# Local and pooled attention in 64x64 parts of the array, by halves of the tokens and by heads

### What does this kernel compute?

```python
# q, k, v: (4, 8, 576, 64), factor = 4
q_d = q.reshape(B, H, 144, 4, D).mean(axis=3)      # k_d and v_d likewise
out_d = sm_attn(q_d, k_d, v_d)                     # softmax(q_d k_d^T / 8) v_d
out_up = np.repeat(out_d, factor, axis=2)
mask = np.abs(pos[:, None] - pos[None, :]) < factor
scores = np.where(mask, scale * np.matmul(q, k.transpose(0, 1, 3, 2)), -1e9)
out_local = np.matmul(softmax(scores), v)
x = (out_up + out_local), as (2304 tokens, 512)
x = (sigmoid(x @ w_gate) * (x @ w_val)) @ w_out    # 512 -> 1536 -> 512
out = soft mixture of 8 experts with 32 slots over x (phi, w1, w2)
```

### What was edited?

The tokens are split into two halves of 288. A query tile is now 58 tokens against 64 keys (5 tiles per half, ten in all, where there were nine of 64 against 70), and the scores of half w and head h go to the rows of head h and the columns w^h of the array, so that four matmuls of 64x64 follow one another in four different parts of the array, in two banks. The pooled scores have four tiles of 36 queries in two banks (Sd0, Sd1) instead of three of 48 in one. The local P v product likewise uses four parts. The transposes of q and k take 48 rows each from either half of the partitions (12 for q and 12 for k, were 6 and 6); those of the local softmax take two halves at once (64 rows by 128 columns, 10, were 18); those of the pooled softmax are 16 (were 12). The product PVd keeps its count and shape. Units that are worked side by side are pairs in `SECOND`: both banks must be free before the first of their matmuls. Up to five units may stand at one place between two gate or val products (was four). The diff is cut to its core; evacuations by ScalarE and VectorE follow the new shapes, with the same number of passes save that exp of the pooled scores has four instead of three, their maximum two instead of one, and the two small copies of the last local tile are gone.

```diff
-UNITS = ("Q0", "Q1", "K0", "K1", "S0", "S1", "Sd", "PdT0", "PdT1", "PVd", "PT0", "PT1", "PV0", "PV1",
+UNITS = ("Q0", "Q1", "K0", "K1", "S0", "S1", "Sd0", "Sd1", "PdT0", "PdT1", "PVd", "PT0", "PT1", "PV0", "PV1",
          "WT", "GP", "GS", "TR", "LG", "LS", "ELT", "SL")
 
-PARTS = {"Q": ("Q0", "Q1", "pool_Q"), "K": ("K0", "K1", "pool_K"), "PT": ("PT0", "PT1"), "PdT": ("PdT0", "PdT1")}
-SECOND = {"PT0": "PT1", "PdT0": "PdT1"}
+PARTS = {"Sd": ("Sd0", "Sd1"), "Q": ("Q0", "Q1", "pool_Q"), "K": ("K0", "K1", "pool_K"), "PT": ("PT0", "PT1"), "PdT": ("PdT0", "PdT1")}
+SECOND = {"Q0": "Q1", "K0": "K1", "S0": "S1", "Sd0": "Sd1", "PT0": "PT1", "PdT0": "PdT1", "PV0": "PV1"}
...
-        return "PT0" not in others and len(own) + len(others) <= 4
+        return "PT0" not in others and len(own) + len(others) <= 5
...
-    TT = 96
-    NT = S // TT
-    QT = 64
-    NQ = S // QT
-    KW = QT + 6
+    HALF = S // 2
+    TT = 48
+    NT = HALF // TT
+    KW = D
+    QT = KW - 6
+    NA = -(-HALF // QT)
+    NQ = 2 * NA
     POOL = 4
     SD = S // POOL
-    DQ = 48
+    DQ = 36
     ND = SD // DQ
     DK = 72
-    TOKEN_TILES = ((0, 4), (4, NT))
-    PT_LAST = NQ - 1
-    PV_TILES = ((0, 6), (6, NQ))
     HEADS = (slice(0, D), slice(D, P))
...
+    def tokens_of(w, a):
+        return HALF * w + QT * a, min(QT, HALF - QT * a)
+
+    def query_start(w, a):
+        return min(tokens_of(w, a)[0], S - KW)
+
+    def key_start(w, a):
+        return min(max(tokens_of(w, a)[0] - 3, 0), S - KW)
...
-                sp.dma_start(dst[:, :, h, :], src[b][2 * p + h].rearrange("(t p) d -> p t d", p=TT)).then_inc(s, 16)
+            for w, rows in enumerate(HEADS):
+                for h in range(2):
+                    sp.dma_start(dst[rows.start:rows.start + TT, :, h, :],
+                                 src[b][2 * p + h][HALF * w:HALF * (w + 1), :].rearrange("(t p) d -> p t d", p=TT)).then_inc(s, 16)
...
+            for w, rows in enumerate(HEADS):
+                lone = w * (NA - 1)
+                first = key_start(w, lone)
+                sp.dma_start(vloc[rows, lone, :, :], mid[:, first:first + KW, :].rearrange("h r d -> r h d")).then_inc(v_in, 16)
+                for h in range(2):
+                    windows = bass.AP(v.tensor, v.offset + ((b * H + 2 * p + h) * S + key_start(w, 1 - w)) * D,
+                                      [[D, KW], [QT * D, NA - 1], [1, D]])
+                    sp.dma_start(vloc[rows, 1 - w:NA - w, h, :], windows).then_inc(v_in, 16)
...
             elif name == "exd":
-                ub, free = banks[at["Sd", arg][1]], bank_free[at["Sd", arg][1]]
-                act.wait_ge(maxd_done, arg + 1)
-                for t in range(ND):
-                    last = nc.scalar.activation(probd[:, t, :], ub[:, t * SD:(t + 1) * SD], ACT.Exp,
-                                                bias=negd[:, t:t + 1], accum_out=smd[:, t:t + 1])
-                last.then_inc(free, 1)
+                for w in range(2):
+                    i = at[f"Sd{w}", arg][1]
+                    act.wait_ge(maxd_done, 2 * arg + w + 1)
+                    for a in range(ND // 2):
+                        t = ND // 2 * w + a
+                        last = nc.scalar.activation(probd[:, t, :], banks[i][:, a * SD:(a + 1) * SD], ACT.Exp,
+                                                    bias=negd[:, t:t + 1], accum_out=smd[:, t:t + 1])
+                    last.then_inc(bank_free[i], 1)
...
             if name in ("Q0", "Q1", "K0", "K1"):
-                u = int(name[1])
                 tok, arrived = (qtok, q_in) if name[0] == "Q" else (ktok, k_in)
-                if u == 0:
-                    pe.wait_ge(arrived, 32 * (arg + 1))
-                t0, t1 = TOKEN_TILES[u]
-                for t in range(t0, t1):
-                    last = nc.tensor.transpose(ub[:, (t - t0) * TT:(t - t0 + 1) * TT],
-                                               tok[:, t, :, :].rearrange("p h d -> p (h d)"), ident[0:TT, 0:TT])
-                last.then_inc(unit_ready, 1)
+                pe.wait_ge(arrived, 16 * QK_DMAS * (arg + 1))
+                for t in range(NT):
+                    last = [nc.tensor.transpose(b[:, t * TT:(t + 1) * TT],
+                                                tok[rows.start:rows.start + TT, t, :, :].rearrange("p h d -> p (h d)"),
+                                                ident[rows.start:rows.start + TT, rows.start:rows.start + TT])
+                            for b, rows in zip(both, HEADS)]
+                for done in last:
+                    done.then_inc(unit_ready, 1)
             elif name in ("S0", "S1"):
-                t0, t1 = ((0, 5), (5, NQ))[int(name[1])]
-                for t in range(t0, t1):
-                    for rows in HEADS:
-                        last = mm(ub[rows, (t - t0) * KW:(t - t0 + 1) * KW], qT[rows, t * QT:(t + 1) * QT],
-                                  kT[rows, key_start(t):key_start(t) + KW], start=True, stop=True)
-                last.then_inc(unit_ready, 1)
-            elif name == "Sd":
+                for a in range(NA):
+                    last = []
+                    for w in range(2):
+                        for h, rows in enumerate(HEADS):
+                            q0, k0 = query_start(w, a), key_start(w, a)
+                            done = mm(both[w][HEADS[w ^ h], a * KW:(a + 1) * KW], qT[rows, q0:q0 + KW], kT[rows, k0:k0 + KW],
+                                      start=True, stop=True)
+                        last.append(done)
+                for done in last:
+                    done.then_inc(unit_ready, 1)
+            elif name == "Sd0":
                 pe.wait_ge(q_pooled, arg + 1)
                 pe.wait_ge(k_pooled, arg + 1)
-                for t in range(ND):
-                    for rows in HEADS:
-                        last = mm(ub[rows, t * SD:(t + 1) * SD], qd[rows, t * DQ:t * DQ + D], kd[rows, :],
-                                  start=True, stop=True)
-                last.then_inc(unit_ready, 1)
+                for a in range(ND // 2):
+                    last = []
+                    for w in range(2):
+                        for h, rows in enumerate(HEADS):
+                            q0 = (ND // 2 * w + a) * DQ
+                            done = mm(both[w][HEADS[w ^ h], a * SD:(a + 1) * SD], qd[rows, q0:q0 + D], kd[rows, :],
+                                      start=True, stop=True)
+                        last.append(done)
+                for done in last:
+                    done.then_inc(unit_ready, 1)
             elif name == "PdT0":
                 pe.wait_ge(normd_done, arg + 1)
                 for c in range(2):
                     for t in range(ND):
                         j = c * ND + t
-                        for b, rows in zip(both, HEADS):
-                            own = slice(rows.start, rows.start + DQ)
-                            nc.tensor.transpose(b[0:DK, j * DQ:(j + 1) * DQ], probd[own, t, c * DK:(c + 1) * DK], ident[own, own])
-
-                pe.wait_ge(norm_done, arg + 1)
-                last = [nc.tensor.transpose(b[0:KW, 2 * ND * DQ:2 * ND * DQ + QT], prob[rows, arg % 2, PT_LAST, :],
-                                            ident[rows, rows]) for b, rows in zip(both, HEADS)]
+                        last = [nc.tensor.transpose(b[0:DK, j * DQ:(j + 1) * DQ], probd[own, t, c * DK:(c + 1) * DK], ident[own, own])
+                                for b, own in zip(both, (slice(rows.start, rows.start + DQ) for rows in HEADS))]
                 for done in last:
                     done.then_inc(unit_ready, 1)
             elif name == "PVd":
                 pe.wait_ge(vd_done, arg + 1)
                 for c in range(2):
                     for h, rows in enumerate(HEADS):
-                        last = mm(ub[rows, 0:SD], vd[:, c, h, :], probdT[:, c, :, h * DQ:(h + 1) * DQ],
-                                  start=c == 0, stop=c == 1)
+                        own = probdT[:, c, :, :, :].rearrange("p w s n -> p (w s) n")[:, h:4 - h:3 - 2 * h, :]
+                        last = mm(ub[rows, 0:SD], vd[:, c, h, :], own, start=c == 0, stop=c == 1)
                 last.then_inc(unit_ready, 1)
             elif name == "PT0":
                 pe.wait_ge(norm_done, arg + 1)
-                for t in range(PT_LAST):
-                    last = [nc.tensor.transpose(b[0:KW, t * QT:(t + 1) * QT], prob[rows, arg % 2, t, :], ident[rows, rows])
+                for a in range(NA):
+                    last = [nc.tensor.transpose(b[:, a * KW:(a + 1) * KW],
+                                                prob[rows, arg % 2, 2 * a:2 * a + 2, :].rearrange("p w n -> p (w n)"), ident[rows, rows])
                             for b, rows in zip(both, HEADS)]
                 for done in last:
                     done.then_inc(unit_ready, 1)
             elif name in ("PV0", "PV1"):
-                t0, t1 = PV_TILES[int(name[2])]
-                if t0 == 0:
```

(104 more changed lines are left out.)

1 line of the change is left out of this document (removed).

### What does the profiler show before the change?

One profiled execution on the slowest core, in us unless ns is written; L12 is line 12 of the kernel. 1 busy time (PEld: TensorE's weight loads), 2 busy tenths in 40 slices (PEclk: granted clock), 3 DMA queues, 4 the chain that ended last, 5 costly groups with the idle time before them and its releaser, 6 DMA issues.

```text
span 571.0 us, 11792 instructions
## 1 busy us (share of the span) xinstructions
PE 536.3 (94%) x4770; PEld 410.2 (72%) x4770; DVE 228.3 (40%) x484; ACT 196.3 (34%) x530; POOL 105.7 (19%) x171
## 2 busy tenths in 40 slices
PE   6797697999999999999999999999999999999983
PEld 5676575887788778778776877787787778864432
DVE  2656675544356253545153525462213221140103
ACT  3636555334343432433333324232223121240012
POOL 8625503222122114211211220300000000000000
PEclk9759889999999999999999999999999999999997
DMA  9875781221122012202210211004403247599948
GB/s 179 218 178 147 201 237 43 67 64 41 25 63 65 22 50 52 71 4 63 53 34 22 65 24 42 21 5 140 156 0 127 95 188 282 216 399 395 400 186 331
DMA packets 86709, 71.00 MB, mean 124 GB/s; under 512 B 61312, under 2 KB 65920, under 8 KB 86656
## 3 DMA queue, kind: packets, MB, share of 16 engines
q1 hardware_dynamic: 86656, 70.25, 39.8%
HBM read 65.52 MB, written 4.72 MB: 123 GB/s over the span
## 4 chain that ended last, share of the span: by engine, by line
PE 85%; DVE 4%; ACT 3%; POOL 3%; issue 3%; POOLq 0%; ACTq 0%; DVEq 0%
PE gateb L1015 26%; PE valb L1015 25%; PE unitb L1025 4%; PE unitb L923 3%; PE unitb L1115 3%; PE gateb L1134 2%; PE unitb L968 2%; PE unitb L1039 2%; PE unitb L1064 2%; PE unitb L916 2%; PE unitb L958 1%; PE unitb L952 1%; PE unitb L931 1%; DVE w_hl L818 1%; DVE outs L1183 1%
## 5 line engine op out<-in xcount | busy, mean ns | idle before, releaser
L1015 PE MATMUL gateb<-w_hl,xhl 128*128 128x512 f32 x648 | 164.1, 403 | 0.8 <-ACT xhl L637 0.8
L1015 PE MATMUL valb<-w_hl,xhl 128*128 128x512 f32 x648 | 162.4, 399 | 0.0
L1015 PEld LDWEIGHTS gateb<-w_hl,xhl 128*128 128x128 f32 x648 | 120.0, 190 | 30.5 <-issue 5.3
L1015 PEld LDWEIGHTS valb<-w_hl,xhl 128*128 128x128 f32 x648 | 118.7, 188 | 25.3 <-issue 1.4
L830 DVE SCALAR_TENSOR_TENSOR hid<-hid,valb 128x512 f32<-128x512 f32 x54 | 37.0, 686 | 121.4 <-PE valb L1015 121.3
L709 ACT ACTIVATE hid<-gateb 128x512 f32<-128x512 f32 x54 | 32.2, 597 | 153.1 <-PE gateb L1015 153.1
L626 POOL TENSOR_TENSOR vd<-v 72x256 f32<-72x256 f32 x16 | 12.6, 787 | 120.4 <-PE unitb L952 101.0
L1025 PE MATMUL unitb<-ident,hid 128*128 128x128 f32 x216 | 32.1, 272 | 2.5 <-DVE hid L830 2.5
L1025 PEld LDWEIGHTS unitb<-ident,hid 128*128 128x128 f32 x216 | 26.4, 140 | 10.0 <-issue 3.7
L637 ACT ACTIVATE hT<-unitb 128x512 f32<-128x512 f32 x54 | 31.8, 592 | 2.1 <-PE unitb L1025 2.1
L618 POOL TENSOR_TENSOR qd<-qT 128x144 f32<-128x144 f32 x16 | 8.1, 504 | 116.0 <-ACT qT L637 115.9
(11 more groups left out here) (176 smaller groups left out, 664.1 us busy)
## 6 DMA issues: line engine op xcount, KB each, us to landing
ew_low<-in_moe_w_dram SPq DMA_DIRECT2D x19, 1024.0 KB, 11.7
ew_high<-in_moe_w_dram SPq DMA_DIRECT2D x13, 1024.0 KB, 7.3
qtok<-in_q_dram SPq DMA_DIRECT2D x32, 144.0 KB, 2.6
ktok<-in_k_dram SPq DMA_DIRECT2D x32, 144.0 KB, 2.9
v<-in_v_dram SPq DMA_DIRECT2D x32, 144.0 KB
out_dram<-outs SPq DMA_DIRECT2D x18, 256.0 KB, 3.0
vloc<-in_v_dram SPq DMA_DIRECT2D x32, 112.0 KB
xraw<-in_moe_w_out_dram SPq DMA_DIRECT2D x12, 256.0 KB, 4.3
```

Source lines behind the costliest of these rows:

```text
L1015: last = mm(bank[:, :], xhl[:, i % NX, x, kk, :], w_hl[:, c, m, w, kk, :], start=j == 0, stop=j == len(order) - 1)
```

### What were the times without the change?

| | |
|---|---|
| time, median of 3 (lowest to highest) | 567.19 us (566.98 to 571.05) |
| span of the profiled execution | 571.0 us |
| PE busy | 536.3 us, 94%, 4770 matmuls |
| PE weight loads busy | 410.2 us |
| DVE busy | 228.3 us, 40% |
| ACT busy | 196.3 us, 34% |
| POOL busy | 105.7 us, 19% |
| chain that ended last | PE 85%, DVE 4%, ACT 3%, POOL 3%, issue 3% |
| DMA | 71.0 MB, 86,656 packets by the core's queue |

### What was expected?

The prediction took TensorE, busy in all 70 us from 200 to 270 us, to set the end in the main part. It summed 567.2 - 16 (main part) - 2 (opening part) + 3 (new waits) to about 552 us, range 539 to 564.

### Did it help?

Run time went up by 1.6%.

The kernel after takes 576.75 us (median of 4, 574.47 to 577.99) against 567.09 us before: ratio 1.0163, 95% interval 1.0114 to 1.0213. The change made it slower.

What follows compares the result with a forecast made beforehand.

Steps and rivals of the forecast that it cites:

- this part about as long as before: Opening part: TensorE busy 37.59 of 45 us and waiting for evacuations; four pairs give perhaps 2 us.
- Cheaper products in the main part: Main part, TensorE: units over four array parts save 1.2 to 1.5 us per pair, 14 to 18 us over twelve pairs.
- Local scores: Main part, TensorE: 40 matmuls at 22 ns take 0.88 us instead of 1.25, a gain of 0.37 us per pair.
- P v: Main part, TensorE: 40 matmuls at 22 ns take 0.88 us instead of 1.05, a gain of 0.17 us per pair.
- the assumed floor of 22 ns: TensorE: shortest matmul spacing seen, from the pooled transposes (0.26 us for 12); nothing showed matmuls or weight loads starting faster.
- the q and k transposes: Main part, TensorE: 0.50 us each before, a gain of 0.3 us per pair for q and k.
- The softmax transposes: Main part, TensorE: 0.57 and 0.26 us before, a gain of 0.2 us per pair.
- the pooled scores: Main part, TensorE: 0.73 us before, a gain of 0.2 us per pair.
- New waits of 2 to 3 us: Whole kernel: holding two banks, five units on four banks and paired units needing both banks free cost 2 to 3 us.
- five units on four banks: Five units may share four banks at one place; one of the causes of 2 to 3 us of new waits.
- The rival forecast of the prediction: TensorE: successive weight loads eat the parts' savings, bank waits of 0.4 us per pair add about 6: 573 us; slower, 0.06.

### Why was the prediction wrong?

**What made the kernel slower is its opening part.** The forecast was 552 us; it came to 576.75 against 567.09. TensorE waits there, in four places, 11.6 us in all, for exponentials whose results it does not need but whose bank it does, and the first loads of v come later behind four more load instructions per pair. In the profiled executions the first gate product starts at 80.85 us instead of 70.91, and from there to the end the span is 6.6 us shorter (493.5 against 500.1 us). Taken with the medians, the opening part lost about 9.7 + 6.6 = 16 us; the prediction had this part about as long as before (2 us gained, 2 to 3 us of waits in both parts together). Two edits that touch almost only this part, the second bank of the pooled scores at a fixed place and the loads and transposes of q and k put back, gave 15.7 us back.

**Cheaper products in the main part: right, but overrated.** The prediction took 1.2 to 1.5 us per pair and 14 to 18 us in all. From the same place in both programs to the end of the token phase (95.69 to 509.49 us before, 105.62 to 512.93 us after) TensorE is busy 411.86 and 402.09 us: 9.8 us less, of which new waits take back 3.3. Local scores gained more than thought (0.51 us per pair, not 0.37) and P v too (0.32, not 0.17), because the matmuls ran one every 18 ns (0.74 us for 40) and the assumed floor of 22 ns did not exist. With the same matmuls ordered over two parts of the array at a time the kernel took 6.8 to 7.9 us more. But the q and k transposes, taken for a gain of 0.3 us, gained nothing: 12 of 48 rows take 0.50 us, as 6 of 96 rows did. The softmax transposes, taken for 0.2 us, gained about 0.1 (0.57 to 0.46 us, 0.26 to 0.29). And the pooled scores, taken for 0.2 us, gained that in four pairs of the main part and nothing in six (0.72 us, where they took 0.73): put back alone, they left the fastest kernel at 558.7 us against 557.2, within the intervals.

**New waits of 2 to 3 us: the step that failed.** The prediction named the second bank of the pooled scores and five units on four banks, but set one small price for both parts and credited the opening part with 2 us. In the main part the waits were near the forecast: TensorE's idle time there rose from 1.9 to 5.2 us. They come from the fifth unit and not from the bank: going back to at most four units at one place gave 3.3 us of main part in a kernel otherwise the same, and the pooled scores in one bank again gave none. In the opening part the bank cost far more. There a pair's units form one dependent sequence with few large products between them, and the second bank comes round in the rotation while ScalarE still has to copy q and k and then take the exponentials. P v, which needs none of that result, waited for its bank 2.4, 3.7 and 3.2 us, and the local scores once 2.3. Giving that bank a fixed place alone brought 576.75 to 569.99 us; taking the exponentials before the copies, with the banks as they were, brought it to 572.2 us.

**A cost the prediction left out: the number of load instructions.** The loads of q and k went from four to eight per pair, with the same bytes. One load of q takes 0.46 to 0.47 us of the issuing queue whether it carries 144 or 72 KB, and the load of v behind them was issued 6.1 instead of 3.2 us after its turn began. Undoing this part alone, loads and transposes, gave 571.66 us. That more instructions are enough, without the transposes, was shown twice: the kernel before with each of these loads merely split in two went from 568.05 to 574.14 us, and the fastest kernel below with the same split from 557.24 to 563.47 us (6.2 us by the medians, 3.8 by the ratios to the kernel before on either chip).

**Clock.** It costs time, but it is not the main cause. The opening part ran at a low granted clock in many stretches (0.69 and 0.59 between 40 and 80 us after, 0.94 and 0.74 before). The 40 matmuls of P v that took 0.73 us in the main part at 1.00 took 1.33 us at 49 us, at 0.50. In the kernel before nearly all of the spread goes with the clock: of 25 executions on one chip those at a mean clock of 0.988 took 564.6 to 565.3 us, those at 0.967 took 572.3 to 572.8. But with only the bank set apart the profiled execution had a lower mean clock than that of the kernel after (0.945 against 0.960) and took 6.4 us less, and of its ten executions the three at 0.978 took 569.2 to 570.2 us and the seven at 0.936 to 0.969 took 568.2 to 571.7. The split loads are less clear: they lowered the clock too, and at like clock 2 of their 6.1 us are left in the kernel before. Whether the later loads cost the rest through the clock, or only together with it, was not isolated.

**Bounds.** The rival forecast of the prediction, weight loads that follow one another and eat up the gain, is refuted for the scores and P v, whose time fell. That its 573 us lie near the measured time is luck: the main part did get faster, and the waits that cost most lay in the opening part. For the transposes of q and k it is open what ate the gain. Twelve with 48 rows took as long as six with 96 (0.50 us), each with 128 columns of weights. The Trainium skill, TensorE: Matmul & The Clock Gate, section LDWEIGHTS, says that the load of weights takes a time that goes with the columns and not the rows; the recorded loads agree as to the rows, 138 ns with 48 and 141 ns with 96 (means, main part). But if such loads one after another had set the pace, twice as many with as many columns each would have taken twice as long, and they did not. What stayed the same is the sum of the moving columns (those that stream through the array), 12 x 48 and 6 x 96; no run here tells more.

The parts of the change that pay, kept with the pooled bank set apart, the q and k loads and transposes as before and at most four units at one place, make a kernel of 557.24 us (0.9817 of before, interval 0.9758 to 0.9877). Of these gains the four-part order of scores and P v carries 6.8 to 7.9 us.

### What carries over to other kernels?

Price a new hold on a buffer in every stage by itself: the second bank of the pooled scores cost next to nothing in the part full of large products and about 7 us, by the run with that bank set apart, in the part where units follow one another. A bank taken in rotation makes a unit wait for whatever holds it, needed or not; look for waits on results that the waiting instruction does not read. Count load instructions as well as bytes; here eight instead of four per pair cost 4 to 6 us in two kernels that otherwise stayed the same. When four small matmuls can stand in four parts of the array, their order in the program decides it: the order alone was worth about 7 us.

### What did the runs show that was not expected?

- Matmuls of 64x64 with 58 to 64 columns over four parts of the array ran one every 18 ns (0.74 us for 40 of the scores, 0.73 of P v) and over two parts one every 28 ns (1.13 us for 40 of P v). The Trainium skill, TensorEngine Tiling (Array Packing), section Overview, promises up to 2x for either dimension of at most 64; from two parts to four the trace shows 1.5 times for P v.
- Transposes of 48 rows in alternating halves of the rows, with 128 columns of weights and 48 moving ones, took 42 ns each, half of the 83 ns of those with 96 rows, 128 columns of weights and 96 moving ones, so nothing was gained by their standing side by side.
- Two edits that each removed a wait gave 6.8 and 5.1 us alone and 15.7 us together, a surplus of 3.8 us that is near what the comparison resolves.
- The pooled scores spread over four parts took 0.72 us in some pairs and 0.51 in others of the same kernel (0.73 over two parts). Why is open.
- Moving the exponentials forward gained 4 us in one kernel and lost 7 in another, by whether the bank or the copy of k was the later wait of the same stretch.
- The kernel before itself varied from 564.6 to 572.8 us over 25 executions on one chip, the more so the lower its granted clock (0.988 to 0.967), while the span from the first gate product on was the same within 0.7 us in two kernels that share this part (500.1 and 500.8 us).
